# The decayed state of a gated linear attention: one product for each pair of heads, or one for each head on half the partitions

**Profiler page.** The page is one execution under the profiler, slowest core; times in us unless marked ns, Lnnn a source line. Parts: engine busy times, 40 slices in busy tenths (PEclk is TensorE's granted clock), DMA queues, the critical chain, the costliest instruction groups (busy, mean ns, idle before and its releaser), DMA issues.

```text
span 994.7 us, 12653 instructions
## 1 busy us (share of the span) xinstructions
PE 979.3 (98%) x5176; PEld 829.4 (83%) x5176; DVE 394.5 (40%) x578; ACT 361.0 (36%) x631; POOL 170.2 (17%) x193
## 2 busy tenths in 40 slices
PE   8899999999999999999999999999999999999996
PEld 8899888888888888888888888888888888888885
DVE  6766433444344334343422224434334343343331
ACT  5546334333333333333323334333233333333322
POOL 2147302210212111212101443001001010010000
PEclk9899999999999999999999999999999999999998
DMA  9731212220321131120003331020010110200101
GB/s 335 259 99 54 69 33 83 66 83 5 104 80 51 28 105 51 51 82 1 1 1 111 96 111 64 1 64 1 22 43 1 35 29 1 64 1 1 33 0 35
DMA packets 34704, 58.47 MB, mean 59 GB/s; under 512 B 2640, under 2 KB 23888, under 8 KB 34640
## 3 DMA queue, kind: packets, MB, share of 16 engines
q1 hardware_dynamic: 34208, 57.47, 18.4%
q10 hardware_dynamic: 432, 0.13, 0.1%
HBM read 48.15 MB, written 9.44 MB: 58 GB/s over the span
## 4 chain that ended last, share of the span: by engine, by line
PE 95%; SPq 2%; DMA 1%; ACT 0%; issue 0%
PE bank L359 30%; PE bank L391 20%; PE bank L458 20%; PE bank L373 15%; PE bank L319 3%; PE bank L295 2%; PE bank L317 2%; PE bank L327 2%; SPq L229 2%; DMA fqk<-in_qkf 1%; PE bank L305 1%; PE bank L340 1%; SPq L222 0%; SPq L217 0%; SPq L226 0%
## 5 line engine op out<-in xcount | busy, mean ns | idle before, releaser
L359 PE MATMUL bank<-xp,wts 128*128 128x512 f32 (+1 forms) x1404 | 317.3, 378 | 0.4 <-DVE xp L681 0.4
L359 PEld LDWEIGHTS bank<-xp,wts 128*128 128x128 f32 x1404 | 249.1, 190 | 45.7 <-DVE xp L681 0.6
L458 PE MATMUL bank<-xp,wts 128*128 128x512 f32 x864 | 211.4, 389 | 0.0
L391 PE MATMUL bank<-hp,wts 128*128 128x512 f32 x864 | 211.1, 389 | 0.0
L522 ACT CAST hp<-hp_raw 128x512 fp32r<-128x512 f32 (+1 forms) x174 | 105.3, 605 | 245.8 <-DVE hp_raw L752 158.3
L458 PEld LDWEIGHTS bank<-xp,wts 128*128 128x128 f32 x864 | 162.2, 188 | 33.7
L391 PEld LDWEIGHTS bank<-hp,wts 128*128 128x128 f32 x864 | 162.2, 188 | 33.7
L373 PE MATMUL bank<-hp,wts 128*128 128x512 f32 (+1 forms) x702 | 163.3, 377 | 0.0
L692 DVE TENSOR_TENSOR hp<-hp_raw,hp 128x512 fp32r<-128x512 f32 (+1 forms) x174 | 118.7, 682 | 92.7 <-ACT hp L522 92.6
L770 DVE TENSOR_TENSOR hp_raw<-act_out 128x512 f32<-128x512 f32 x96 | 80.8, 842 | 178.6 <-ACT act_out L601 178.6
L752 DVE TENSOR_TENSOR hp_raw<-bank,act_out 128x512 f32<-128x512 f32 (+1 forms) x78 | 50.7, 650 | 243.2 <-PE bank L359 241.3
(11 more groups left out here) (69 smaller groups left out, 581.5 us busy)
## 6 DMA issues: line engine op xcount, KB each, us to landing
fqk<-in_qkf SPq DMA_DIRECT2D x24, 512.0 KB, 5.3
wts_raw<-in_w SPq DMA_DIRECT2D x12, 576.0 KB, 11.4
fqk<-in_qkf SPq DMA_DIRECT2D x24, 258.0 KB, 4.1
fqk<-in_qkf SPq DMA_DIRECT2D x24, 256.0 KB, 2.6
wts_raw<-in_w SPq DMA_DIRECT2D x16, 384.0 KB, 3.3
vn<-in_vt SPq DMA_DIRECT2D x24, 192.0 KB, 5.3
x2d<-x2s SPq DMA_DIRECT2D x6, 768.0 KB, 4.7
xp_raw<-x2d SPq DMA_DIRECT2D x6, 768.0 KB, 4.3
```

What stands on the lines that cost most here:

```text
L359: mm = nc.tensor.matmul(banks[bank][:, 0:tokens.size], wts[:, slot, wpart, bass.ts(t, P)], xp[c % 2][:, xpart, t, tokens], start=(i == 0), ...
L391: mm = nc.tensor.matmul(banks[ACC2[t]][:], wts[:, 2 * j + 1, wpart, bass.ts(t, P)], hp[(N1 + m) % HS][:, hpart, :], start=(j == 0 and i == 0),
L458: mm = nc.tensor.matmul(banks[UP2[m % 4]][:], wts[:, 2 * j, wpart, bass.ts(t, P)], xp[g % 2][:, xpart, t, :], start=(i == 0), stop=(i == 3 ...
```

**Old kernel.**

| | before |
|---|---|
| median of 3 runs | 996.08 us (995.43 to 996.23) |
| profiled execution | 996.5 us, span 994.7 us |
| mean granted tensor clock | 0.993 |
| tensor engine busy (products / weight loads) | 979.3 us (98%) / 829.4 us (83%) |
| vector engine busy | 394.5 us (40%) |
| scalar engine busy | 361.0 us (36%) |
| GpSimd busy | 170.2 us (17%) |

**Reference program.**

```python
# B, H, S, D = 4, 8, 768, 48
f = 1.0 / (1.0 + np.exp(-f_logit))
for t in range(S):
    state = f[:, :, t, :, None] * state + np.einsum('bhd,bhe->bhde', k[:, :, t], v[:, :, t])
    y[:, :, t] = np.einsum('bhd,bhde->bhe', q[:, :, t], state)
x = y.transpose(0, 2, 1, 3).reshape(B * S, H * D)           # 3072 x 384
# then two feed-forward layers in float32
xn = x / np.sqrt(np.mean(x * x, axis=-1, keepdims=True) + 1e-06) * rms_g
g, val = xn @ w_gate, xn @ w_val                             # 384 -> 1536
x = (g * sigmoid(g) * val) @ w_out                           # 1536 -> 384
r = np.maximum(x @ w_in, 0.0)                                # 384 -> 2048
out = (r * r) @ w_out2                                       # 2048 -> 384
```

**Change tried.** The product of the state's update is made for each head: the 64 columns of k that belong to the head are the weights, the 48 columns of v are the moving side, and the result goes to the half of the partitions that belongs to the head. Each of the eight results is 64x48 instead of four of 128x96. The off-diagonal blocks are no longer made; the vector engine adds (or, for the first unit of a batch, copies) the two halves of the partitions in two instructions, and GpSimd clears the whole state once at the start. The counts on which others wait for the addition are doubled.

```diff
             def new_state(u):
                 p_kv, v = banks[bank_set(u)[1]], vn[u % IN]
                 pe.wait_ge(kgn_copied, u + 1)
-                for p in range(PAIRS):
-                    mm = nc.tensor.matmul(p_kv[:, bass.ts(p, 2 * D)], kgn[:, bass.ts(p, P)],
-                                          v[:, 2 * p:2 * p + 2, :].rearrange("p h d -> p (h d)"), start=True, stop=True)
+                for h in range(H):
+                    mm = nc.tensor.matmul(p_kv[bass.ts(h % 2, DP), bass.ts(h, D)], kgn[:, bass.ts(h, DP)], v[:, h, :],
+                                          start=True, stop=True)
                 mm.then_inc(kv_made, 1)
...
             def add_state(u):
                 dve.wait_ge(kv_made, u + 1)
-                kv, st = (banks[bank_set(u)[1]][:, 0:DM].rearrange("p (a n) -> p a n", a=PAIRS),
-                          state[:, u % B, :, :])
-                if u < B:
-                    nc.vector.tensor_copy(st, kv).then_inc(kv_added, 1)
-                else:
-                    dve.wait_ge(state_decayed, u - B + 1)
-                    nc.vector.tensor_tensor(st, kv, st, ALU.add).then_inc(kv_added, 1)
+                dve.wait_ge(state_cleared, 1)
+                for half in range(2):
+                    rows, n = bass.ts(half, DP), bass.ts(half, D)
+                    kv, st = (banks[bank_set(u)[1]][rows, 0:DM].rearrange("p (a n) -> p a n", a=PAIRS)[:, :, n],
+                              state[rows, u % B, :, n])
+                    if u < B:
+                        nc.vector.tensor_copy(st, kv).then_inc(kv_added, 1)
+                    else:
+                        dve.wait_ge(state_decayed, u - B + 1)
+                        nc.vector.tensor_tensor(st, kv, st, ALU.add).then_inc(kv_added, 1)
...
+            nc.gpsimd.memset(state[:], 0.0).then_inc(state_cleared, 1)
             nc.gpsimd.memset(eps[:], EPS).then_inc(pool_consts, 1)
```

More of the change, by code:

```diff
@@ L114, in fused @@
         k_turned, kgn_copied = sem("k_turned"), sem("kgn_copied")
-        y_made, kv_made, kv_added = sem("y_made"), sem("kv_made"), sem("kv_added")
+        y_made, kv_made, kv_added, state_cleared = sem("y_made"), sem("kv_made"), sem("kv_added"), sem("state_cleared")
         end_made, endd_made, min_made, state_decayed = (sem("end_made"), sem("endd_made"), sem("min_made"),
@@ L289, in scores @@
                     if has_state(before):
-                        pe.wait_ge(kv_added, before + 1)
+                        pe.wait_ge(kv_added, 2 * before + 2)
                     else:
@@ L366, in down @@
                 if n == 0:
-                    pe.wait_ge(kv_added, 2)
+                    pe.wait_ge(kv_added, 4)
                     pe.wait_ge(x_scaled, 2)
@@ L793, in decay_state @@
                 pool.wait_ge(endd_made, u - B + 1)
-                pool.wait_ge(kv_added, u - B + 1)
+                pool.wait_ge(kv_added, 2 * (u - B) + 2)
                 st = state[:, u % B, :, :].rearrange("p a (s n) -> p a s n", s=2)
```

**Outcome.** Run time stayed within half a per cent, down by 0.3%.

| | before | after |
|---|---|---|
| median | 995.54 us (994.35 to 996.23, 9 runs) | 992.45 us (991.79 to 993.27, 9 runs) |
| profiled execution, span | 996.5 us, 994.7 us | 991.8 us, 990.2 us |
| mean granted tensor clock in it | 0.993 | 0.998 |
| tensor engine busy (products / weight loads) | 979.3 / 829.4 us | 974.8 / 822.2 us |
| vector engine busy | 394.5 us | 400.0 us |

The ratio is 0.997, with a 95% interval of 0.996 to 0.998: the kernel became 3.1 us faster (2 to 4 us by the interval). The forecast was 3 to 3.5 us slower, 999.5 us.

A forecast was written before the change was run, and what follows sets the result against it. The tensor engine was taken as the bound: 4.4 us more over 20 units by the scores' pace, up to 6.4 with the guess, or 0 to 2 by exact halving; the middle, 3 to 3.5 us more, gave 999.5 us, range 992.5 to 1009.

The forecast's parts named there:

- What bounds the kernel: Whole kernel: the tensor engine sets the end, so time added to its queue in each of 20 units is paid in full.
- The pace is set by the load of 128 weight columns: State products before the change: loading 128 weight columns sets 110 ns an instruction, and the moving side's width is hidden.
- The pace of the new products: State's update, 16 instructions with 64 weight columns: 0.88 to 1.10 us a unit, against 0.88 us for eight before.
- an exact halving: State products: the load halves, 16 instructions take 0.88 us again; nothing added, up to 2 us with the guess for turning.
- the precedent: Scores, 16 instructions of alternating halves in 1.10 us, 69 ns each: 0.22 us more a unit, 4.4 us for 20.
- the case of overlapping halves: State products: both column halves load and run at once, 16 take about 0.6 us, kernel near 992 us; faster had 0.2.
- The turn of the form: Tensor engine, from full to halved products: some 0.1 us more a unit, a guess from no row; raises 4.4 to 6.4 us.
- The other engines: Vector engine's two half adds and GpSimd's clearing: no cost, except perhaps a few tenths of a us once in the opening.

**Why the prediction was wrong.**

**What bounds the kernel: right.** The forecast said that the tensor engine sets the end and that its time is paid in full. With each product made by head with the full 128 weight columns, the kernel took 1011.4 us, 16.0 us more, at 0.89 us a unit in the steady part; the engine's own queue grew by as much (1.77 us for sixteen instructions against 0.88 us for eight).

**The pace is set by the load of 128 weight columns: right.** Half as wide a moving side at full weights still took 111 ns an instruction.

**The pace of the new products: wrong, and this turned the sign.** The forecast took 55 ns an instruction (an exact halving, 0.88 us for sixteen) as the lower end of its sum and 69 ns (the pace of the products for the scores, 1.10 us for sixteen instructions on half the rows) as the precedent, so 0 to 0.22 us more a unit. It set the case of overlapping halves, 0.6 us and 992 us, aside as the strongest way to be wrong. That case is what happened: the products take 0.28 us less a unit, and 0.13 us less are left after the turns of the form. The main cause of the gain is that neighbouring products on different halves of the array's columns overlap: sixteen take 0.60 us, 37.5 ns each, and 29 ns each in a longer row. Their starts come in pairs 7 ns apart, one pair every 58 ns, where one full instruction took 112 ns. With the very same products in the order of one half and then the other they took 0.87 us, and the kernel 997.12 us instead of 992.45, a little slower than before the change (ratio 1.0019). There the starts are single and 58 ns apart, but for the middle, where the order turns from one half to the other. So halving the weight columns brings 112 down to 58 ns an instruction, which does no more than pay for twice as many, and the gain is all from putting neighbours on different halves.

The rule stands in the Trainium skill, "TensorE: Matmul & The Clock Gate", section "Why this matters for your kernels": products with fewer than 128 weight columns whose results go to distinct column groups run concurrently. This case agrees: 0.60 us in turns, 0.87 us not. The same page, section "The mechanism", says that a weight load overlaps running products only where the row group differs. All products here have all 128 rows, and order alone still changed the time of sixteen from 0.87 to 0.60 us, so something more overlaps between two column halves. In turns the weight loads start two at a time like the products, 7 ns apart, so by the starts both overlap.

**Why the precedent misled.** The products for the scores are halved by rows: each of their sixteen instructions has 64 rows and 128 weight columns, and streams 128 columns. The new ones have all rows, 64 weight columns and stream 48. The trace of the kernel before shows that the score instructions start two at a time as well. Counted in stretches that begin just before the first start (products of L295 alone):

```profile
400.80:401.05 0.25, 0.23 (x4) 1.00 0.00 0
400.80:401.14 0.34, 0.32 (x4) 1.00 0.00 0
400.80:401.16 0.36, 0.34 (x6) 1.00 0.00 0
```

The two of a pair start 7 ns apart, the pairs 112 ns apart, and 214 ns the first time. Eight pairs at 112 ns are 0.89 us; the other 0.20 us of the 1.10 us lie behind the first pair and the last. So 69 ns was no pace of one instruction after another, but two at a time at the 112 ns of a full load, with a fixed part added. That two halves work side by side was to be read there before the change. Taken apart and scaled by the weight columns, the same row gives about the right answer: 8 times 56 ns, 0.20 us of fixed part and the guessed 0.1 us make 0.75 us against 0.88, by this estimate 2.6 us less for 20 units. The width of the moving side did not matter at 128 weight columns: instructions with 48 and 96 moving columns went one every 112 ns, and those of the scores, with 128, two every 112 ns.

**The turn of the form: near, by luck, and then too small.** The forecast guessed 0.1 us; 0.10 us is seen ahead of the products. With the products made twice the second set took 0.47 us, which shows a further 0.13 us in the 0.60, and 0.01 to 0.06 us is lost behind. Without these 0.24 to 0.29 us a unit the gain would be 0.41 us a unit (0.88 less 0.47), 8.2 us in all; 2.7 us are left of it in the steady balance of 0.134 us a unit.

**The other engines: right.** Two half adds take 706 ns against 554 ns and GpSimd clears for 1.38 us at the start. With these and the full products the kernel took 995.24 us (ratio 0.9999, 0.999 to 1.0008); with the halved products and the old single add it took 992.65 us (ratio 0.9972). The tensor engine's side is the whole effect.

**The range.** 992.5 to 1009 us missed 992.45 by 0.05 us. The fault is not the edge but the centre: the case that the columns overlap had no row against it, and "faster" was given one chance in five. The pace of the scores spoke for it, since 69 ns for 128 weight columns is already less than the 100 to 110 ns of a full load. That this case was priced at 992 us, so near the measured time, is in part luck: its 0.6 us alone makes 5.6 us less than the 996.08 us that the forecast started from, 990.5 us, and only with the guessed 2 us for the turns is it 992.5.

**What stays open.** Whether the 58 ns of an instruction on its half are set by the load of 64 columns or by the 48 columns of v was not tried: that the moving side did not matter at 128 weight columns speaks for the load, but no run had 64 weight columns with another width. The rate at which instructions are taken does not set them, since two start 7 ns apart. Why the turn of the form costs time, ahead of the products, behind the last pair and in the work that follows, is not shown.

**What to carry to other kernels.**

Small products that are bound by the load of their weights can gain from being cut by weight columns, but only if neighbours are put on different column halves; write the loop so that the halves take turns, since the same products grouped by half gave the gain back and more (4.7 us here). Each stay in the halved form has a fixed price, some 0.25 us here against 0.88 us of work, so gather such products in one place before judging the form. Before a row of another shape serves as precedent, look at its single starts, take its fixed part out, and scale the rest by the weight columns, not by the share of the array it uses.

**What the runs showed of the hardware.**

- Sixteen float32 instructions of 128x64 weights and 48 moving columns: 0.60 us in turns of the column halves, 0.87 us without turns; a second set behind the first in turns 0.47 us.
- In turns they start in pairs 7 ns apart, a pair every 58 ns; grouped by half they start singly, 58 ns apart, but for the middle. Row halves with 128 weight columns (the scores) also start in pairs, one every 112 ns.
- Behind the last pair of halved products the next full one starts after 0.16 us; ahead of the first pair 0.10 us more pass than between full products.
- With 128x128 weights the same width took 1.77 us for sixteen; a moving side of 96 columns did not change the time of one (110 and 111 ns as means of the group; their single starts are 112 ns apart in both).
- The length shown for one weight load fell far less than the pace, from 192 to 138 ns (median), as the listing of the line shows, of before and then of after (engine, operation, count: shortest/median/longest ns):

```profile
L327 PEld LDWEIGHTS bank<-vn,kgn x136: 192/192/192, 50.4 to 409.9; 128*128 128x128 f32 x136
```

```profile
L327 PEld LDWEIGHTS bank<-vn,kgn x256: 132/138/138, 66.5 to 406.2; 128*64 128x64 f32 x128
```

- Adds on the vector engine: 64x192 elements out of the product bank took 353 ns, 128x384 took 554 ns; a quarter of the elements for 64% of the time.
